# The low remainder product on 64 array rows, with the chunks of a hidden layer taken in groups of four

## The diff under test

For units 2 to 32 the order on TensorE is by groups of four chunks: the four products of `w_in_rem` with `x_low`'s remainder, then the other four matmuls of the first product of each chunk, then the second product of the four chunks of the group before. The low remainder product uses only the rounded weights of the 64 remainder channels, so 64 array rows; even chunks take partitions 0 to 63, odd chunks 64 to 127. Its weights are copied once to both halves (`w_rem_twice`) and its operand once per tile (`x_rem_low`), each by two DMAs. The product of the weights' rest with `x_low`'s remainder, which was part of the 128-row product, is no longer computed in these units. `g_full`, `g_high` and `g_low` have eight slots instead of four. Two VectorE transposes and an addition of the tile before come one chunk later.

```diff
-    TURN_A, TURN_B, ADD_B = 3, 4, 5
+    TURN_A, TURN_B, ADD_B = 4, 5, 6
...
+        w_rem_twice = sb("w_rem_twice", [P, F], F32R)
...
+        x_rem_low = [sb(f"x_rem_low{b}", [P, N], F32R) for b in range(2)]
-        g_full = sb("g_full", [P, RING, N])
-        g_high = sb("g_high", [P, RING, N], F32R)
-        g_low = sb("g_low", [P, RING, N], F32R)
+        g_full = sb("g_full", [P, G_RING, N])
+        g_high = sb("g_high", [P, G_RING, N], F32R)
+        g_low = sb("g_low", [P, G_RING, N], F32R)
...
+            def double_w_rem():
+                sp.wait_ge(w_rem_split, PIECES)
+                for r in range(2):
+                    sp.dma_start(w_rem_twice[r * HALF_P:(r + 1) * HALF_P, :].bitcast(F32),
+                                 w_in_rem[0::2, :].bitcast(F32)).then_inc(w_rem_doubled, 16)
+
+            def move_x_rem(t, half):
+
+                sp.wait_ge(x_low_ready, t + 2)
+                for r in range(2):
+                    sp.dma_start(x_rem_low[half][r * HALF_P:(r + 1) * HALF_P, :].bitcast(F32),
+                                 x_low[half][r::2, 1, :].bitcast(F32)).then_inc(x_rem_moved[half], 16)
...
+                    if first and half == 1:
+                        double_w_rem()
                     if not (first and half == 0):
+                        move_x_rem(t, half)
                         store(t - 1, 1 - half)
...
+            def rem_product(c, half, row):
+
+                rows = slice(row * HALF_P, (row + 1) * HALF_P)
+                nc.tensor.matmul(h_bank[c % RING][:, :], w_rem_twice[rows, c * P:(c + 1) * P],
+                                 x_rem_low[half][rows, :], start=True, stop=False)
+
+            def main_product(c, half):
+                cols = slice(c * P, (c + 1) * P)
+                xh, xl, h = x_high[half], x_low[half], h_bank[c % RING][:, :]
+                nc.tensor.matmul(h, w_in_high[:, cols], xh[:, 0, :], start=False, stop=False)
+                nc.tensor.matmul(h, w_in_low[:, cols], xh[:, 0, :], start=False, stop=False)
+                nc.tensor.matmul(h, w_in_rem[:, cols], xh[:, 1, :], start=False, stop=False)
+                nc.tensor.matmul(h, w_in_high[:, cols], xl[:, 0, :], start=False, stop=True).then_inc(h_ready, 1)
+
+            def grouped_steps(unit, half, moved, before):
+
+
+                pe.wait_ge(x_low_ready, unit + 1)
+                pe.wait_ge(x_rem_moved[half], moved)
+                for g in range(GROUPS):
+
+                    pe.wait_ge(g_high_ready, unit * CH + g * RING)
+                    for c in range(g * RING, (g + 1) * RING):
+                        rem_product(c, half, c % 2)
+                    for c in range(g * RING, (g + 1) * RING):
+                        main_product(c, half)
+                    for c in range((g - 1) * RING, g * RING):
+                        if g > 0:
+                            second_product(unit, c, half, WHOLE)
+                        else:
+                            second_product(unit - 1, CH + c, *before)
+
             def pair(i):
-                unit_steps(i * 2 + 1, 0, WHOLE, (1, WHOLE))
-                unit_steps(i * 2 + 2, 1, WHOLE, (0, WHOLE))
+                grouped_steps(i * 2 + 1, 0, i * 32, (1, WHOLE))
+                grouped_steps(i * 2 + 2, 1, i * 32 + 32, (0, WHOLE))
...
-            unit_steps(2, 1, WHOLE, (0, RIGHT))
+            pe.wait_ge(w_rem_doubled, 32)
+            grouped_steps(2, 1, 32, (0, RIGHT))
```

More of the change, by code:

```diff
@@ L50, in conv_mlp_program @@
     RING = 4
+    G_RING = 2 * RING
+    GROUPS = CH // RING
+    HALF_P = P // 2
     REM = Q * DR
@@ L53, in conv_mlp_program @@
     EPS = 1e-9
-    assert 2 * DR == DM and CH % RING == 0 and LAG <= RING and PAD < ROWS
+    assert 2 * DR == DM and CH % G_RING == 0 and LAG == RING and PAD < ROWS and REM == HALF_P
     LEFT, RIGHT, WHOLE = slice(0, N // 2), slice(N // 2, N), slice(0, N)
-    TURN_A, TURN_B, ADD_B = 3, 4, 5
+    TURN_A, TURN_B, ADD_B = 4, 5, 6
     SHIFT, EXP, SUM, SCALE = 7, 8, 10, CH - 1
@@ L173, in conv_mlp_program @@
         x_low_ready = sem("x_low_ready")
+        w_rem_doubled = sem("w_rem_doubled")
+        x_rem_moved = [sem(f"x_rem_moved{b}") for b in range(2)]
         h_ready = sem("h_ready")
@@ L313, in second_product @@
                 a, b = out_a[half][:, n], out_b[half][:, n]
-                gh, gl = g_high[:, c % RING, n], g_low[:, c % RING, n]
+                gh, gl = g_high[:, c % G_RING, n], g_low[:, c % G_RING, n]
                 pe.wait_ge(g_low_ready, unit * CH + (c + 1))
@@ L383, in hidden @@
                 h = h_bank[c % RING][:, n]
-                nc.scalar.activation(g_full[:, c % RING, n], h, ACT.Silu)
-                nc.scalar.activation(g_high[:, c % RING, n], h, ACT.Silu).then_inc(g_high_ready, 1)
+                nc.scalar.activation(g_full[:, c % G_RING, n], h, ACT.Silu)
+                nc.scalar.activation(g_high[:, c % G_RING, n], h, ACT.Silu).then_inc(g_high_ready, 1)
             def round_in(n):
@@ L525, in split_hidden @@
             def split_hidden(unit, c, n):
-                s = c % RING
+                s = c % G_RING
                 dve.wait_ge(g_high_ready, unit * CH + (c + 1))
```

## What the kernel has to compute

```python
# x: 4 x 4096 x 192, weight_gen: 4 x 4096 x 8 x 7
w = np.exp(w - max(w)); w = w / (sum(w) + 1e-09)          # softmax over the window of 7
out = np.einsum('bshk,bskhg->bshg', w, x_unf)              # causal window of 7 rows of x, per head
x = out.reshape(16384, 192)
h = x @ w_in                                               # 192 -> 2048
g = h * (1.0 / (1.0 + np.exp(-h)))                         # Silu
return (g @ w_out).astype(np.float32)                      # 2048 -> 192
```

## The kernel as it stood

| | |
|---|---|
| median of three runs | 1206.9 us |
| span of the profiled execution | 1204.8 us |
| PE busy | 1174.3 us (97%), 5298 matmuls |
| PEld busy | 978.2 us (81%), 5298 weight loads |
| DVE busy | 888.0 us (74%) |
| ACT busy | 648.2 us (54%) |
| granted TensorE clock, 600 to 1000 us | 1.00 |
| DMA share, 600 to 1000 us | 0.09 |

### One profiled run, no edit

One profiled execution on the slowest core, in us unless ns is written; L12 is line 12 of the kernel. 1 busy time (PEld: TensorE's weight loads), 2 busy tenths in 40 slices (PEclk: granted clock), 3 DMA queues, 4 the chain that ended last, 5 costly groups with the idle time before them and its releaser, 6 DMA issues.

```text
span 1204.8 us, 15239 instructions
## 1 busy us (share of the span) xinstructions
PE 1174.3 (97%) x5298; PEld 978.2 (81%) x5298; DVE 888.0 (74%) x1252; ACT 648.2 (54%) x1156; POOL 24.1 (2%) x21
## 2 busy tenths in 40 slices
PE   2899999999999999999999999999999999999998
PEld 2898888888888888888888888888888888888887
DVE  6978777777687776777777687776787777687743
ACT  3565656556565555655556564555655556564553
POOL 4300000000000000000000000000000000000000
PEclk9899999999999999999999999999999999999999
DMA  5001011100101001010000101001010000100000
GB/s 183 27 18 39 32 39 32 33 11 27 39 31 39 25 6 39 31 39 31 17 22 31 39 31 39 15 16 39 31 39 31 13 26 31 39 31 13 14 1 26
DMA packets 12656, 37.99 MB, mean 32 GB/s; under 512 B 1425, under 2 KB 3744, under 8 KB 12320
## 3 DMA queue, kind: packets, MB, share of 16 engines
q1 hardware_dynamic: 12640, 37.77, 9.4%
HBM read 25.16 MB, written 12.58 MB: 31 GB/s over the span
## 4 chain that ended last, share of the span: by engine, by line
PE 96%; DVE 2%; DMA 1%; ACT 0%; issue 0%; SPq 0%; DVEq 0%
PE out_a L318 10%; PE out_a L320 10%; PE out_a L319 10%; PE h_bank L308 10%; PE out_b L321 10%; PE out_b L322 10%; PE h_bank L309 10%; PE h_bank L303 10%; PE h_bank L302 10%; PE h_bank L304 10%; DVE conv L506 1%; DMA x_win<-in_x_lanes 1%; DVE term L501 1%; DVE g_low L528 0%; DMA x_win<-zeros 0%; DVE conv L501 0%
## 5 line engine op out<-in xcount | busy, mean ns | idle before, releaser
L384 ACT ACTIVATE g_full<-h_bank 128x512 f32<-128x512 f32 (+1 forms) x528 | 308.9, 585 | 516.6 <-PE h_bank L309 516.4
L528 DVE TENSOR_TENSOR g_low<-g_full,g_high 128x512 fp32r<-128x512 f32 (+1 forms) x528 | 356.5, 675 | 299.5 <-ACT g_high L385 297.8
L385 ACT ACTIVATE g_high<-h_bank 128x512 fp32r<-128x512 f32 (+1 forms) x528 | 306.5, 581 | 0.0
L318 PE MATMUL out_a<-g_high,w_out_high 128*128 128x512 f32 (+1 forms) x528 | 202.8, 384 | 4.1 <-DVE g_low L528 4.1
L302 PE MATMUL h_bank<-x_high,w_in_high 128*128 128x512 f32 (+1 forms) x528 | 202.8, 384 | 4.0 <-ACT x_high L378 4.0
L308 PE MATMUL h_bank<-x_low,w_in_high 128*128 128x512 f32 (+1 forms) x528 | 202.8, 384 | 0.1
L309 PE MATMUL h_bank<-x_low,w_in_rem 128*128 128x512 f32 (+1 forms) x528 | 202.8, 384 | 0.0
L303 PE MATMUL h_bank<-x_high,w_in_low 128*128 128x512 f32 (+1 forms) x528 | 202.7, 384 | 0.0
L304 PE MATMUL h_bank<-x_high,w_in_rem 128*128 128x512 f32 (+1 forms) x528 | 202.7, 384 | 0.0
L320 PE MATMUL out_a<-g_low,w_out_high 128*128 128x512 f32 (+1 forms) x528 | 202.4, 383 | 0.0
L319 PE MATMUL out_a<-g_high,w_out_low 128*128 128x512 f32 (+1 forms) x528 | 202.4, 383 | 0.0
(11 more groups left out here) (44 smaller groups left out, 654.7 us busy)
## 6 DMA issues: line engine op xcount, KB each, us to landing
x_win<-in_x_lanes SPq DMA_DIRECT2D x31, 528.0 KB, 3.6
out_lanes<-rows_out SPq DMA_DIRECT2D x32, 384.0 KB, 2.3
gen<-in_gen_lanes SPq DMA_DIRECT2D x16, 224.0 KB, 3.6
w_in_raw<-in_w_in_main SPq DMA_DIRECT2D x1, 1024.0 KB, 9.8
w_rem_raw<-in_w_in_rem SPq DMA_DIRECT2D x2, 512.0 KB, 4.7
w_out_raw<-in_w_out_main SPq DMA_DIRECT2D x1, 768.0 KB, 8.5
w_rem_odd<-in_w_in_rem SPq DMA_DIRECT2D x1, 512.0 KB, 6.1
x_win<-in_x_lanes SPq DMA_DIRECT2D x1, 384.0 KB, 9.6
```

What stands on the lines that cost most here:

```text
L318: nc.tensor.matmul(a, w_out_high[:, c, :], gh, start=start, stop=False)
L384: nc.scalar.activation(g_full[:, c % RING, n], h, ACT.Silu)
L528: nc.vector.tensor_tensor(g_low[:, s, n], g_full[:, s, n], g_high[:, s, n].bitcast(F32), ALU.subtract).then_inc(g_low_ready, 1)
```

## On the chip

Slower: a run takes 1.2% more time than it did.

The kernel with the change takes 1220.8 us (median of four runs, 1219.5 to 1223.1) against 1207.1 us before: 13.7 us more, a ratio of 1.0117 with a 95% interval of 1.0103 to 1.0132. It is slower, and the forecast of 1178 us was the wrong way round, though 1220.8 us lies inside its range, near the upper end of 1224.

A forecast was written before the change was run, and what follows sets the result against it. The prediction took TensorE to bound the kernel wherever the change acts. It summed 1207 - 56 (halved products) + 25 (mode changes) + 3 (start) = 1179 and forecast 1178 us, range 1156 to 1224.

The forecast's parts named there:

- The gain of 56 us: TensorE, 31 x 16 = 496 chunks: 64-row products running side by side save 0.113 us per chunk, 0.45 per group.
- The price of a change of mode, 0.1 us: TensorE, 248 changes between 128-row and 64-row work: 0.2 us per group of four chunks, 25 us in all.
- way to slower: TensorE's mode changes lose overlap and uncover the weight load: 0.35 us twice per group, 87 us, 1241 us; slower overall 0.24.
- ScalarE "ends near 6.5 us" and stays hidden: ScalarE in an 8.7 us group: 4 x 1.19 us of work starting about 1.4 us in, so it stays hidden.
- The start, 2 to 4 us: One wait before unit 2, for the last ScalarE results and late copy of tile 1, adds some 2 to 4 us.
- the store's 2.3: Landing time of 2.3 us, read from a store, assumed for the DMA copy of the operand.
- The operand's copy in the steady part, hidden by half a microsecond: Next tile's operand arrives near 8 us into the last group, about half a microsecond to spare; late VectorE may cost something.

## Afterwards

### Why the prediction was wrong

**The main cause.** The forecast was 1178 us, 29 us faster, and the measured time is 1220.8 us, 13.7 us slower. The change halves one matmul in ten by letting two 64-row products run side by side, and pays it all back where TensorE changes between 128-row and 64-row work, twice in each group of four chunks. A change costs 0.21 to 0.22 us, 0.44 per group, and the gain is 0.45. Shown twice: two more changes per group, with the same matmuls, made a group 9.47 us long and not 9.05; and a kernel that had the time of as many matmul starts as the change and no change of mode took 8.61 us per group and 1161.9 us in all, 57 less than the same order with every product on 128 rows. The timeline of the change agrees: across its two changes of mode, four starts take 1.31 us where 0.91 would do. What remains, the 13.7 us by which the kernel got slower, are first copies that land late and a wait for ScalarE that the order by groups brings. With units 2 and 3 kept off the copies and ScalarE's table loads taken away as well, the kernel took 1206.6 us, 1.0005 of before.

**The gain of 56 us: right.** With all 64-row products on the same half the kernel took 1281.0 us, 60.2 more than the change, and four products 1.20 us where they take 0.73. The Trainium skill, TensorE: Matmul & The Clock Gate, Part 3: Packing small matmuls — row/col tiling, says that small matmuls at different tile positions of the array can run concurrently. The traces agree, at 0.48 us per group of four.

**The price of a change of mode, 0.1 us: wrong, and the step that failed.** The prediction counted only a part of the overlap that two consecutive records have, 0.1 us per change, 0.2 per group, 25 us in all. It was 0.44 per group, or 124 x 0.44 = 55 us. The timeline says why. In 128-row work a weight load begins when the matmul before it begins, so it is hidden. At a change it begins 0.31 us after that start, and the new matmul starts with it, 0.32 us after the last one and not 0.227: 0.09 us lost, which is nearly the 0.1 that the prediction took for the whole. It left out the second part: the matmul after that starts another 0.33 us later (601.14 to 601.47) and not 0.227, 0.10 us more, and the first matmul of the new mode is recorded for 0.50 and not 0.39 us. The two parts are 0.19 us of the 0.22. The second is read here as the matmul waiting for its own weight load, which is no longer covered; no run takes it apart. The prediction had such a part only in its way to slower, with the whole load of 0.19 us and the whole overlap of 0.16 us, 0.35 per change and 1241 us; the truth lay between. The Trainium skill, TensorEngine Tiling (Array Packing), Key Properties, says that changing the tiling mode drains TensorE. The traces agree in part: the next load is held back until 0.31 us after the last matmul's start, but that is still some 0.08 us before that matmul's modelled end (600.16 + 0.39 = 600.55).

**ScalarE "ends near 6.5 us" and stays hidden: right for most groups, wrong where it mattered.** In an ordinary group its last activation ended 5.9 us after the group's first matmul. (The forecast took 1.19 us per chunk, the sum of two records; records overlap on ScalarE too, and its activations start 0.48 to 0.50 us apart.) The sum counted its Silu work and left out the exponentials, which come once per pair of units with two table loads of 1.28 us: 3.2 us from the first load to the next Silu, and 5.9 + 3.2 = 9.1 us is as long as a group. Before, no matmul waited for ScalarE, as TensorE freed one bank after another and waited for one chunk at a time. The groups ask for the last `g_high` of all four chunks at once. That made 14 groups 9.28 us long, 3.2 us; and in unit 2, without a late copy ahead of it, it cost 4.2 us, the lower clock behind the wait included: the first two groups took 9.50 and 10.82 us with the loads and 7.01 and 9.10 without. Taking the loads away moved the kernel from 1214.9 to 1206.6 us. That the order by groups is dear by itself shows in the kernel with that order and the old 128-row product, with no copies: 1219.1 us, 12.4 over before.

**The start, 2 to 4 us: mis-sized.** It was about 10 us: 3.96 us of waiting for the first operand, 2.8 us in the group behind it (lower clock, table loads) and 3.3 us for the operand of unit 3. The first copy was issued behind two copies of the weights of 512 KB each, which took 8.4 and 10.9 us from issue to landing, and took 3.55 us in the chain where the store's 2.3 had been assumed. The second of the weights' copies landed at 77.9 us, only 0.6 us before the operand, so both were late for unit 2; the forecast had no term for the weights. With the first units kept on 128 rows the kernel took 1214.9 us, 5.9 less than the change; part of what the copies cost had hidden a wait for ScalarE that then came to light.

**The operand's copy in the steady part, hidden by half a microsecond: right.** It took 2.8 us from issue to landing, and after unit 3 TensorE never waited for it: it landed 0.4 us ahead of the unit's first matmul in every second unit and 0.9 us in the others.

Sum: 1207 - 56 + 55 + 10 + 3 = 1219 us, against 1220.8 measured. Of the 40 us by which this sum lies above the forecast's own, 1179, the changes of mode are 30.

### What to carry to other kernels

With products of 512 columns as here: before packing small products on halves of the array, price the changes of mode: here one cost 0.22 us, about one 512-column matmul, so a visit to 64-row work must save more than two full matmuls to be worth anything, and four products in two pairs save exactly two. Regrouping work to make fewer such visits turns waits for one chunk into waits for the last of several; look up the longest stretch of the feeding engine in a group, table loads included, not its mean. A kernel that leaves the uncertain cost out but keeps the number of starts tells in one run what a change could be worth.

### What the runs showed of the hardware

- Two 64-row matmuls on different halves run side by side: in the kernel with two pairs per group both are over 0.50 us after the first one's start. Four in two pairs are over in 0.73 us; on one half they need 1.20 us.
- A change between 128-row and 64-row work costs 0.21 us (two more per group) or 0.22 us (none in place of two), and the load of the first weights of the new mode starts 0.31 us after the last matmul's start rather than with it. The first matmul of the new mode is recorded for 0.50 us and not 0.39.
- TensorE's clock fell to its lower level, 1.2 GHz, after 3.96 us without work (granted clock 0.83 from 80 to 90 us), and in the kernel with the groups alone after a wait of 2.31 us (0.83 in the same stretch, records of 0.63 us). In the kernel with the product left out for odd chunks the same wait of 2.31 us left it at 1.00, so the length of a wait does not decide it alone. Without the table loads there was no such wait, and the clock in that stretch was 1.00.
- A table load on ScalarE takes 1.28 us. An exponential between Silus takes two of them, 3.2 us from the first load to the next Silu.
